# The second routing of a two-stage mixture of experts: logits with tokens in the partitions, the expert chosen on unscaled logits, pads behind the loads

## Chip, cores and metric

One NeuronCore of a Trainium2 chip. The metric is the device time of one execution in microseconds (us), the median of several runs.

## What is computed

Attention with separate softmaxes of q and k gives x, 4608 tokens of 512 values. Then come two mixtures of eight experts each, and both choose one expert for each token. The first leaves tokens with a skip score of zero or less as they are; the second takes every token, and divides by the norm of the token before its router.

```python
def _moe_ref(x, w_skip, w_gate, w1, w2):          # first mixture
    do_compute = x @ w_skip > 0
    xc = x[do_compute]
    logits = xc @ w_gate                           # 512 -> 8
    e_idx = argmax(logits); gate_w = softmax(logits)[e_idx]
    y = gate_w * (relu(xc @ w1[e]) @ w2[e])        # 512 -> 1024 -> 512, by expert
    out[do_compute] = xc + y

def _moe2_ref(x, expert_emb, tau, w1, w2):         # second mixture
    xn = x / (norm(x) + 1e-06)
    en = expert_emb / (norm(expert_emb) + 1e-06)
    logits = xn @ en.T / tau
    expert_idx = argmax(logits); gate_w = softmax(logits)[expert_idx]
    out = gate_w * (relu(x @ w1[e]) @ w2[e])       # by expert
```

## The kernel before

The program has three parts, one behind the other. The first (lines 235 to 794) computes the attention, routes its 4608 tokens and scatters them as rows of 516 floats (512 values, gate, token number) into a table `rows` in memory with sixteen regions: eight for the experts of the first mixture, eight for those of the second. The other two parts are `experts_block(0)` and `experts_block(1)`, the first and the second expert stage.

An expert stage loops over the eight experts, and for each over its tiles of 128 rows; how many there are is read from the counts at run time. In this input the first stage has 31 tiles (5, 1, 1, 4, 1, 5 and 14 for the last two experts), the second 39. The last tile of a region is filled up with pad rows: SP writes 128 rows of pads behind a region's last row (`pad_region`, line 110), and a semaphore `fill` tells that they have landed. SP's loop for an expert first pads the next expert's region (`pad_next`, line 921), then loads the expert's tiles one by one (line 920, 258 KB each, into one buffer `xa`, which is free when PE has transposed it and ACT has copied it into `xring`).

Matmuls run as three products of high and low parts in a reduced float type. PE transposes a tile (line 1173), ACT casts the high part (1054), DVE subtracts for the low part (1285), PE runs 24 matmuls with w1 (`mm1`, 1091, in two halves), ACT applies the ReLU to each half (1068), PE transposes (1122), ACT and DVE split again (1024 `h_parts`, 1215 `h_low`), and PE runs 24 matmuls with w2 (`mm2`, 1110). The stages lag: in one turn of the loop PE transposes tile g, runs mm2 of tile g-2, the transposes of h of tile g-1 and mm1 of tile g.

Each expert's 4 MB of weights come in four chunks. POOL issues the loads, ACT casts the high part of a chunk (1013), DVE or POOL subtract for the low part (877), and then the chunk's buffer is loaded again. In an expert's first tile ACT casts the two chunks of its own w2, in its second and third those of the next expert's w1. An expert of one tile does the latter behind its only tile (`after`).

The first stage also does the second routing, for tile g-2 of each turn. DVE adds the result into x2 (`y_out`, 1228), ACT squares it with a sum (`squares`, 1030), PE transposes x2 (1130) and ACT copies that (1035). PE computes the logits with the router as weights and tokens as columns, so that they lie with experts in the partitions (`logits`, 1138); ACT copies them (1038), PE turns them (`logits_T`, 1144). ACT then copies x2 into `outb` (1041). DVE meanwhile computes the norm by Newton steps (`newton_sqrt`), scales the logits by one over norm and tau (1248), takes the maximum, subtracts it and makes the one-hot row (`route_start`, 1235). In the next turn ACT takes the exponential (`lexp`, 1044), PE counts ranks by two small matmuls between the halves of mm2 (`ranks`, 1147), and DVE adds up the exponentials, writes the gate and computes the row's place (`route_end`, 1260); POOL scatters the row into the second mixture's region. All engines run in the order of their own program; they meet by semaphores.

Of the kernel before, what the change touches and what calls it, by code (L numbers as in the profile page):

```python
# [72 lines left out]
def program(nc, q, k, v, w_skip, w_gate, emb, tau, w1, w2, out):  # L73
    ctx = ExitStack()
    with ctx:
# [94 lines left out]
        lt2 = sb("lt2", [E, P])  # L170
# [627 lines left out]
        NSTEP_1, NSTEP_2 = 21, 8  # L798

        def experts_block(m):  # L800
# [5 lines left out]
                "w1_hi", "w2_hi", "w1_lo", "w2_lo", "x2T", "x2Tc", "ssq", "copied", "lg", "lt", "tb", "diff", "lexp",  # L806
# [105 lines left out]
            with nc.Block() as block:  # L912
                @block.sync
                def _(sp):
# [6 lines left out]
                    def pad_next(e, g):  # L921
# [7 lines left out]
                    tile_loops(sp, pad_next, tile)  # L929
# [66 lines left out]
                def _(act):  # L996
# [36 lines left out]
                    def x2_T(t):  # L1033
# [3 lines left out]
                        act.wait_ge(z["lg"], t + 1)  # L1037
                        nc.scalar.copy(lt2[:, :], ps[0:E, 7, 0:P]).then_inc(z["lt"], 1)

# [4 lines left out]
                    def lexp(t):  # L1044
                        act.wait_ge(z["diff"], t + 1)
                        nc.scalar.activation(le2[:, :], lg2[:, :], ACT.Exp).then_inc(z["lexp"], 1)
# [25 lines left out]
                    if route:  # L1072
                        lag3(None, lexp)
                        lag2(None, squares)
                    lag1(None, h_parts)
                    if route:
                        lag2b(None, x2_T)
# [7 lines left out]
                def _(pe):  # L1085
# [68 lines left out]
                    lag2 = [lagging(pe, 2) for _ in range(5)]  # L1154
# [14 lines left out]
                    def tile(e, t, g, e2):  # L1169
# [12 lines left out]
                        if route:  # L1182
# [14 lines left out]
                    def route_rest():  # L1197
                        if route:
                            for lag, what in zip(lag2[2:], (x2_T, logits, logits_T)):
                                lag(None, what)  # L1200
# [9 lines left out]
                def _(dve):  # L1210
# [24 lines left out]
                    def route_start(t):  # L1235
# [3 lines left out]
                        dve.wait_ge(z["ssq"], t + 1)  # L1239
                        newton_sqrt(dve, st, f["nrm"][:, :], f["ss"][:, :], f["t"][:, :],  # L1240
                                    f["half_s"][:, :], f["half_y"][:, :])
                        st.then(dve.tensor_scalar(f["nrm"][:, :], f["nrm"][:, :], EPS_NORM, None, ALU.add))
                        st.then(dve.reciprocal(f["t"][:, :], f["nrm"][:, :]))
                        st.did(dve.tensor_scalar(f["valid"][:, :], kept[:, TOK:TOK + 1], float(N), None, ALU.is_lt))
                        st.then(dve.tensor_scalar(f["nrm"][:, :], f["t"][:, :], invtau[:, 0:1], None, ALU.mult))
                        st.did(dve.tensor_scalar(f["skip"][:, :], f["valid"][:, :], -PAD_INDEX, PAD_INDEX, ALU.mult, ALU.add))
# [101 lines left out]
```

## Time and profile before

| | before |
|---|---|
| median of 3 runs | 1271.33 us (1270.24 to 1273.96) |
| profiled execution | 1272.03 us, of which 1270.4 us span |
| PE busy | 1115.1 us, 88% |
| PE weight loads busy | 903.0 us, 71% |
| DVE busy | 573.7 us, 45% |
| ACT busy | 498.6 us, 39% |
| POOL busy | 367.6 us, 29% |

The span is the time from the first to the last instruction of one execution on the chip. Attention and first routing take up to some 240 us of it, the first expert stage up to 760 us, the second the rest. PE is the engine of the matmuls, PEld its weight loads, which can run beside matmuls; DVE, ACT, POOL and SP are the vector, scalar, general and synchronization engines, and a q behind a name is the engine's sequencer. A busy share is an average over the three parts; what an edit is worth is read in its own part.

### The profile page before, as it was taken

The numbers are of one execution on the slowest core, as the hardware profiler recorded it, in microseconds if no ns is written. First come the engines' busy times: TensorE is split into PE (matmuls) and PEld (weight loads), VectorE is DVE, ScalarE is ACT, GpSimd is POOL, SyncE is SP. The second block draws the span as 40 slices with busy tenths as digits, with TensorE's granted clock in tenths as the row PEclk, the third lists the DMA queues.
The fourth block names the chain that finished last, engine by engine and source line by source line (L and its number), as shares of the span: only waits on it lengthen the run. The fifth ranks groups of instructions, "written<-read, shape, count | busy, mean of one in ns | idle before, by whom it ended". The sixth has DMA issues, their size and how long they took to land. (4 is left out here: it accounts for less than half of the span.)

```text
span 1270.4 us, 25584 instructions
## 1 busy us (share of the span) xinstructions
PE 1115.1 (88%) x5796; PEld 903.0 (71%) x5797; DVE 573.7 (45%) x1682; ACT 498.6 (39%) x826; POOL 367.6 (29%) x304
## 2 busy tenths in 40 slices
PE   4787685199779989999999948999999999999995
PEld 4776684177557667777777736888888888888884
DVE  4467678045656566464655542221323232123331
ACT  3445352143454544443543314223334332244342
POOL 3114664320453251130400003003232320043343
PEclk9988897599889989999999978999999999999998
DMA  7547412432444153041321014211424231123420
GB/s 300 214 165 271 153 76 80 171 126 98 149 146 159 58 196 126 26 150 61 128 66 33 25 43 140 74 50 53 170 68 151 74 136 41 54 78 147 179 98 15
DMA packets 45339, 144.60 MB, mean 114 GB/s; under 512 B 6455, under 2 KB 7479, under 8 KB 43264
## 3 DMA queue, kind: packets, MB, share of 16 engines
q0 software_dynamic: 24800, 89.01, 19.5%
q1 hardware_dynamic: 19296, 55.23, 12.7%
q8 instruction: 12, 0.20, 0.1%
q10 hardware_dynamic: 1216, 0.04, 0.1%
q14 instruction: 15, 0.12, 0.0%
HBM read 113.95 MB, written 32.15 MB: 115 GB/s over the span
## 5 line engine op out<-in xcount | busy, mean ns | idle before, releaser
L1091 PE MATMUL ps<-wts,xs 128*128 x1680 | 439.7, 410 | 27.7 <-DVE xs L1285 27.7
L1110 PE MATMUL ps<-wts,hs 128*128 x1680 | 413.4, 400 | 3.3 <-DVE hs L1215 2.8
L1091 PEld LDWEIGHTS ps<-wts,xs 128*128 128x128 f32 x1680 | 310.4, 192 | 99.8 <-issue 36.0
L1110 PEld LDWEIGHTS ps<-wts,hs 128*128 128x128 f32 x1680 | 308.5, 188 | 71.9 <-issue 5.4
L877 POOL TENSOR_TENSOR wts<-stage,wts 128x2048 f32 x32 | 149.0, 4658 | 98.5 <-ACT wts L1013 98.3
L1024 ACT CAST hs<-ps 128x1024 fp32r<-128x1024 f32 x70 | 70.5, 1007 | 193.4 <-PE ps L1122 193.4
L1285 DVE TENSOR_TENSOR xs<-ps,xs 128x512 fp32r<-128x512 f32 x70 | 48.2, 689 | 209.7 <-ACT xs L1054 209.7
L973 POOL DMA_INDIRECT out<-outb,idx x39 | 47.5, 1218 | 310.8 <-DVE outb L1232 304.2
L1068 ACT ACTIVATE hr<-ps 128x512 f32<-128x512 f32 x140 | 81.5, 594 | 122.6 <-PE ps L1091 122.6
L1215 DVE TENSOR_TENSOR hs<-ps,hs 128x1024 fp32r<-128x1024 f32 x70 | 85.7, 1224 | 76.6 <-ACT hs L1024 76.6
L1013 ACT CAST wts<-stage 128x2048 f32 x62 | 116.3, 1908 | 2.1 <-issue 1.8
L877 DVE TENSOR_TENSOR wts<-stage,wts 128x2048 f32 x30 | 81.5, 2726 | 39.7 <-ACT wts L1013 39.7
L968 POOL DMA_INDIRECT rows<-outb,idx x31 | 31.7, 1024 | 218.7 <-DVE idx L1277 198.7
L1231 DVE CAST idx<-xring x39 | 6.0, 154 | 175.1 <-PE ps L1110 174.8
L1030 ACT ACTIVATE sq<-x 128x512 bf16<-128x512 f32 x31 | 19.6, 631 | 163.1 <-DVE x L1228 163.1
L206 POOL DMA_DIRECT2D stage<-in_w x60 | 45.5, 758 | 128.2 <-DVE wts L877 105.4
L1173 PE MATMUL ps<-ident,xa 128*128 128x128 f32 x280 | 43.2, 278 | 39.7 <-DMA xa<-rows 37.5
L1122 PE MATMUL ps<-ident,hr 128*128 128x128 f32 x560 | 72.6, 273 | 0.5 <-ACT hr L1068 0.5
L1122 PEld LDWEIGHTS ps<-ident,hr 128*128 128x128 f32 x560 | 65.3, 140 | 10.4 <-ACT hr L1068 1.0
L1173 PEld LDWEIGHTS ps<-ident,xa 128*128 128x128 f32 x280 | 34.7, 142 | 51.0 <-DMA xa<-rows 37.7
L1054 ACT CAST xs<-ps 128x512 fp32r<-128x512 f32 x70 | 41.0, 586 | 52.4 <-PE ps L1173 46.9
L545 PE MATMUL ps<-kvn,w_high_place 128*128 128x164 f32 x256 | 50.4, 350 | 2.4 <-DVE lgh L690 2.4
(173 smaller groups left out, 1097.1 us busy)
## 6 DMA issues: line engine op xcount, KB each, us to landing
stage<-in_w POOLq DMA_DIRECT2D x60, 1024.0 KB, 5.7
xa<-rows SPq DMA_DIRECT2D x70, 258.0 KB, 2.7
kT<-in_k SPq DMA_DIRECT2D x8, 1152.0 KB, 5.1
vb<-in_v SPq DMA_DIRECT2D x8, 1024.0 KB, 7.5
w_high_place<-in_q SPq DMA_DIRECT2D x6, 768.0 KB, 9.0
w_low_place<-in_q SPq DMA_DIRECT2D x6, 768.0 KB, 6.5
rows<-padrow SPq DMA_DIRECT2D x16, 258.0 KB, 3.5
stage<-in_w SPq DMA_DIRECT2D x4, 1024.0 KB, 9.4
```

The source lines that it names most:

```text
L545: i = nc.tensor.matmul(ps[:, bank, at:at + 2 * SLOT], eqT[g % 2][:, r * P:(r + 1) * P], kvn[:, low % 2, r, :], start=True, stop=True)
L877: eng.tensor_tensor(chunk_of(1, e, c), stage[:, c * WCH:(c + 1) * WCH], chunk_of(0, e, c).bitcast(F32), ALU.subtract).then_inc(z[w + "_lo" ...
L973: pool.indirect_dma_start(out, bass.IndirectOffsetOnAxis(ap=idx2[:, par:par + 1], axis=0), outb[:, par, 0:D], None, bounds_check=last_row, ...
L1013: nc.scalar.copy(chunk_of(0, e, c), stage[:, c * WCH:(c + 1) * WCH]).then_inc(z["w1_hi" if c < 2 else "w2_hi"], 1)
L1024: nc.scalar.copy(hs[:, 0, :, :], ps[:, 3:5, :].rearrange("p a (c t) -> p (a c) t", t=P)).then_inc(z["hs_hi"], 1)
L1068: nc.scalar.activation(hr[:, half * 512:(half + 1) * 512], ps[:, 1 + half, :], ACT.Relu).then_inc(z["relu"], 1)
L1091: i = nc.tensor.matmul(ps[:, 1 + half, :], xs[:, a, c, :], wts[:, bass.ds(par, 1), w, c * F + half * 512:c * F + half * 512 + 512].rearran ...
L1110: i = nc.tensor.matmul(ps[:, 5, :], hs[:, a, c, :], wts[:, bass.ds(par, 1), w, KC * F + c * D:KC * F + (c + 1) * D].rearrange("p o n -> p ...
L1122: i = nc.tensor.transpose(ps[:, 3 + c // 4, (c % 4) * P:(c % 4 + 1) * P], hr[:, c * P:(c + 1) * P], ident[:, :])
L1173: i = nc.tensor.transpose(ps[:, 0, c * P:(c + 1) * P], xa[:, c * P:(c + 1) * P], ident[:, :])
L1215: dve.tensor_tensor(hs[:, 1, :, :], ps[:, 3:5, :].rearrange("p a (c t) -> p (a c) t", t=P), hs[:, 0, :, :].bitcast(F32), ALU.subtract).the ...
L1285: dve.tensor_tensor(xs[:, 1, :, :], ps[:, 0, :].rearrange("p (c t) -> p c t", t=P), xs[:, 0, :, :].bitcast(F32), ALU.subtract).then_inc(z[ ...
```

## The change

- `logits` now has the transposed tokens as weights and the router's eight columns moving, so that the result has tokens in the partitions. It lies in eight columns of the same PSUM bank, behind the sixteen of the ranks. `logits_T`, ACT's copy `lt2` and their semaphores go.
- The expert is chosen on unscaled logits: the maximum is taken and subtracted straight from PSUM. One over norm and tau becomes the `scale` of the exponential, whose sum ACT gives with `accum_out`. DVE's scaling and sum go, and `route_end` waits for the ranks first.
- Behind the loop ACT runs `h_parts` before `squares`.
- SP pads the next expert's region behind the loads of an expert, not ahead of them. This holds in both expert stages.

```diff
-        NSTEP_1, NSTEP_2 = 21, 8
+        NSTEP_1, NSTEP_2 = 19, 7
+        LG = 2 * E
...
-                    tile_loops(sp, pad_next, tile)
+                    tile_loops(sp, None, tile, pad_next)
...
                         nc.scalar.copy(x2T[:, :, :], ps[:, 6, :].rearrange("p (c t) -> p c t", t=P)
                                        ).then_inc(z["x2Tc"], 1)
-                        act.wait_ge(z["lg"], t + 1)
-                        nc.scalar.copy(lt2[:, :], ps[0:E, 7, 0:P]).then_inc(z["lt"], 1)
-
                         free(t)
...
                     def lexp(t):
                         act.wait_ge(z["diff"], t + 1)
-                        nc.scalar.activation(le2[:, :], lg2[:, :], ACT.Exp).then_inc(z["lexp"], 1)
+                        act.wait_ge(z["scale"], t + 1)
+                        nc.scalar.activation(le2[:, :], lg2[:, :], ACT.Exp, scale=f["nrm"][:, 0:1],
+                                             accum_out=f["sum"][:, :]).then_inc(z["lexp"], 1)
...
                         lag3(None, lexp)
-                        lag2(None, squares)
                     lag1(None, h_parts)
                     if route:
+                        lag2(None, squares)
                         lag2b(None, x2_T)
...
                         pe.wait_ge(z["x2Tc"], t + 1)
-                        pe.wait_ge(z["idx"], t)
+                        pe.wait_ge(z["diff"], t)
                         for c in range(KC):
-                            i = nc.tensor.matmul(ps[0:E, 7, 0:P], router[:, c, E:2 * E], x2T[:, c, :],
+                            i = nc.tensor.matmul(ps[:, 7, LG:LG + E], x2T[:, c, :], router[:, c, E:2 * E],
                                                  start=(c == 0), stop=(c == KC - 1))
                         i.then_inc(z["lg"], 1)
 
-                    def logits_T(t):
-                        pe.wait_ge(z["lt"], t + 1)
-                        nc.tensor.matmul(ps[:, 7, 0:E], lt2[:, :], ident[0:E, 0:E], start=True,
-                                         stop=True).then_inc(z["tb"], 1)
-
                     def ranks(t):
                         pe.wait_ge(z["hot"], t + 1)
+                        pe.wait_ge(z["idx"], t)
...
                             lag2[3](g, logits)
-                            mm1(g, par, 1, range(2, 3))
-                            lag2[4](g, logits_T)
-                            mm1(g, par, 1, range(3, KC))
+                            mm1(g, par, 1, range(2, KC))
...
                         dve.wait_ge(z["ssq"], t + 1)
+                        dve.wait_ge(z["lexp"], t)
                         newton_sqrt(dve, st, f["nrm"][:, :], f["ss"][:, :], f["t"][:, :],
...
-                        dve.wait_ge(z["tb"], t + 1)
-                        st.then(dve.tensor_scalar(lg2[:, :], ps[:, 7, 0:E], f["nrm"][:, 0:1], None, ALU.mult))
-                        st.then(dve.tensor_reduce(f["max"][:, :], lg2[:, :], AX, ALU.max))
-                        dve.tensor_scalar(lg2[:, :], lg2[:, :], f["max"][:, 0:1], None, ALU.subtract).then_inc(z["diff"], 1)
+                        dve.tensor_scalar(f["nrm"][:, :], f["t"][:, :], invtau[:, 0:1], None, ALU.mult).then_inc(z["scale"], 1)
+                        dve.wait_ge(z["lg"], t + 1)
+                        st.then(dve.tensor_reduce(f["max"][:, :], ps[:, 7, LG:LG + E], AX, ALU.max))
+                        dve.tensor_scalar(lg2[:, :], ps[:, 7, LG:LG + E], f["max"][:, 0:1], None, ALU.subtract
+                                          ).then_inc(z["diff"], 1)
...
+                        dve.wait_ge(z["rank"], t + 1)
+                        st.did(dve.tensor_tensor(pos2[:, :], ps[:, 7, 0:E], base[:, E:NR], ALU.add))
+                        st.then(dve.tensor_tensor(base[:, E:NR], ps[:, 7, E:2 * E], base[:, E:NR], ALU.add))
+                        st.then(dve.tensor_tensor(pos2[:, :], pos2[:, :], hot2[:, :], ALU.mult))
+                        dve.wait_ge(z["copied"], t + 1)
+                        st.did(dve.tensor_copy(ob[:, TOK:ROW], kept[:, TOK:ROW]))
                         dve.wait_ge(z["lexp"], t + 1)
-                        st.then(dve.tensor_reduce(f["sum"][:, :], le2[:, :], AX, ALU.add))
-                        st.then(dve.tensor_scalar(f["sum"][:, :], f["sum"][:, :], EPS, None, ALU.add))
...
+                        st.did(dve.tensor_scalar(f["sum"][:, :], f["sum"][:, :], EPS, None, ALU.add))
                         st.then(dve.tensor_reduce(f["pos"][:, :], pos2[:, :], AX, ALU.add))
+                        st.then(dve.reciprocal(ob[:, GATE:GATE + 1], f["sum"][:, :]))
```

## Rows read from the trace of the kernel before

**Rows 1.** Busy by stretch: us, then each engine's (records), PEclk, DMA share, GB/s.

```profile
600.00:650.00 50.00, 50.00 (x261) 38.78 (x259) 30.09 (x117) 25.14 (x41) 15.87 (x10) 1.00 0.35 118
780.00:1250.00 470.00, 470.00 (x2255) 385.12 (x2254) 136.14 (x162) 169.20 (x214) 126.93 (x76) 1.00 0.29 99
```

**Rows 2.** PE timeline inside a first-stage tile: start, duration, engine, line, records.

```profile
385.05 1.64 PE L1091 MATMUL ps<-wts,xs 128*128 x6
386.61 1.04 PE L1138 MATMUL ps<-x2T,router 128*8 128x128 f32 x8
387.58 0.96 PE L1091 MATMUL ps<-wts,xs 128*128 x3
388.48 0.38 PE L1144 MATMUL ps<-ident,lt 8*128 8x8 f32 x2
388.79 0.97 PE L1091 MATMUL ps<-wts,xs 128*128 x3
389.59 0.60 PE L1173 MATMUL ps<-ident,xa 128*128 128x128 f32 x4
```

**Rows 3.** Waits, 300 to 700 us: waiter <- releaser: total us, times, longest.

```profile
ACT lt L1038 <- PE ps L1138: 44.4, 25, 1.8
...
PE ps L1091 <- DVE xs L1285: 22.9, 3, 7.6
```

**Rows 4.** Timeline of an expert with one tile and its successor's start.

```profile
320.05 0.59 ACT L1035 COPY x2T<-ps 128x512 f32<-128x512 f32 x1 [1.45 <-PE ps L1130]
...
322.82 0.62 ACT L1041 COPY outb<-x 128x512 f32 x1 [0.15 <-issue]
323.35 3.71 ACT L1013 CAST wts<-stage 128x2048 f32 x2
...
330.16 8.80 DVE L877 TENSOR_TENSOR wts<-stage,wts 128x2048 f32 x2 [5.12 <-ACT wts L1013]
...
339.98 5.26 PE L1091 MATMUL ps<-wts,xs 128*128 x12 [7.64 <-DVE xs L1285]
```

**Rows 5.** Timeline of the end of the first stage.

```profile
734.49 0.99 ACT L1024 CAST hs<-ps 128x1024 fp32r<-128x1024 f32 x1
...
741.02 0.10 PEld L1149 LDWEIGHTS ps<-hot,before 128*128 128x128 bf16 x1 [0.42 <-DVE hot L1256]
...
752.19 0.21 DVE L1277 TENSOR_SCALAR idx<-f_pos,f_skip 128x1 f32 x1
```

**Rows 6.** Chain of waits at the second stage's start: start, us, what.

```profile
759.23 0.04 SPq L923
...
760.67 0.03 SPq L826
...
761.10 2.80 DMA xa<-rows
```

**Rows 7.** SP's lines at the first stage's start: durations, first and last start; landing.

```profile
L823 SPq SEQ_ASSERT  x1: 18/18/18, 240.4 to 240.4; - x1
...
L920 SPq FUSED_REGOPS  x1: 132/132/132, 242.6 to 242.6; - x1
...
DMA to landing us min/median/max: 3.4/3.4/3.4
```

**Rows 8.** Timeline of PE's weight loads around line 523 (attention part).

```profile
47.45 1.00 PEld L523 LDWEIGHTS ps<-router,w_low_place 128*128 128x128 f32 x8
48.28 0.51 PEld L532 LDWEIGHTS ps<-ident,w_high_place 128*128 128x128 f32 x4
```

**Rows 9.** Line 523: ns of one weight load, min/median/max.

```profile
L523 PEld LDWEIGHTS ps<-router,w_low_place x64: 190/192/338, 28.0 to 197.8; 128*128 128x128 f32 x64
```

**Rows 10.** Timeline of PE's weight loads at the ranks, line 1149.

```profile
282.48 0.10 PEld L1149 LDWEIGHTS ps<-hot,before 128*128 128x128 bf16 x1 [0.28 <-issue]
...
282.52 0.53 PEld L1110 LDWEIGHTS ps<-wts,hs 128*128 128x128 f32 x3
```

**Rows 11.** Line 1030: ns of the accumulator read behind an ACT sum.

```profile
L1030 ACT ACTIVATION_READ_ACCUMULATOR sq<-x x31: 185/187/188, 272.4 to 746.0; 128x1 f32 x31
```

More of the change, by code:

```diff
@@ L169, in program @@
         sq2 = sb("sq2", [P, D], BF16)
-        lt2 = sb("lt2", [E, P])
         xring = sb("xring", [P, 4, ROW])
@@ L805, in experts_block @@
                 "xa", "x_T", "xs_hi", "xs_lo", "keep", "mm2", "y", "h_T", "hs_hi", "hs_lo", "mm1", "relu",
-                "w1_hi", "w2_hi", "w1_lo", "w2_lo", "x2T", "x2Tc", "ssq", "copied", "lg", "lt", "tb", "diff", "lexp",
+                "w1_hi", "w2_hi", "w1_lo", "w2_lo", "x2T", "x2Tc", "ssq", "copied", "lg", "scale", "diff", "lexp",
                 "hot", "rank", "idx", "dve", "dve2", "cnt", "fill", "fill_C")}
@@ L920, in tile, with pad_next @@
                         sp.dma_start(xa[:, :], rows[bass.ds((m * E + e) * CAP + t * P, P), :]).then_inc(z["xa"], 16)
-                    def pad_next(e, g):
+                    def pad_next(e, n):
                         with sp.If(e < E - 1):
@@ L1153, in _ @@
                     lag1 = lagging(pe, 1)
-                    lag2 = [lagging(pe, 2) for _ in range(5)]
+                    lag2 = [lagging(pe, 2) for _ in range(4)]
                     lag3 = lagging(pe, 3)
@@ L1198, in route_rest @@
                         if route:
-                            for lag, what in zip(lag2[2:], (x2_T, logits, logits_T)):
+                            for lag, what in zip(lag2[2:], (x2_T, logits)):
                                 lag(None, what)
@@ L1239, in route_start @@
                         dve.wait_ge(z["ssq"], t + 1)
+                        dve.wait_ge(z["lexp"], t)
                         newton_sqrt(dve, st, f["nrm"][:, :], f["ss"][:, :], f["t"][:, :],
                                     f["half_s"][:, :], f["half_y"][:, :])
+                        st.did(dve.tensor_scalar(f["valid"][:, :], kept[:, TOK:TOK + 1], float(N), None, ALU.is_lt))
                         st.then(dve.tensor_scalar(f["nrm"][:, :], f["nrm"][:, :], EPS_NORM, None, ALU.add))
+                        st.did(dve.tensor_scalar(f["skip"][:, :], f["valid"][:, :], -PAD_INDEX, PAD_INDEX, ALU.mult, ALU.add))
                         st.then(dve.reciprocal(f["t"][:, :], f["nrm"][:, :]))
-                        st.did(dve.tensor_scalar(f["valid"][:, :], kept[:, TOK:TOK + 1], float(N), None, ALU.is_lt))
-                        st.then(dve.tensor_scalar(f["nrm"][:, :], f["t"][:, :], invtau[:, 0:1], None, ALU.mult))
-                        st.did(dve.tensor_scalar(f["skip"][:, :], f["valid"][:, :], -PAD_INDEX, PAD_INDEX, ALU.mult, ALU.add))
-                        dve.wait_ge(z["tb"], t + 1)
-                        st.then(dve.tensor_scalar(lg2[:, :], ps[:, 7, 0:E], f["nrm"][:, 0:1], None, ALU.mult))
-                        st.then(dve.tensor_reduce(f["max"][:, :], lg2[:, :], AX, ALU.max))
-                        dve.tensor_scalar(lg2[:, :], lg2[:, :], f["max"][:, 0:1], None, ALU.subtract).then_inc(z["diff"], 1)
+                        dve.tensor_scalar(f["nrm"][:, :], f["t"][:, :], invtau[:, 0:1], None, ALU.mult).then_inc(z["scale"], 1)
[3 more added lines that the diff above has]
+                                          ).then_inc(z["diff"], 1)
                         dve.wait_ge(z["diff"], t + 1)
@@ L1264, in route_end @@
                         ob = outb[:, bass.ds(t & 1, 1), :].rearrange("p o n -> p (o n)")
-                        dve.wait_ge(z["lexp"], t + 1)
-                        st.then(dve.tensor_reduce(f["sum"][:, :], le2[:, :], AX, ALU.add))
-                        st.then(dve.tensor_scalar(f["sum"][:, :], f["sum"][:, :], EPS, None, ALU.add))
-                        dve.wait_ge(z["copied"], t + 1)
-                        st.did(dve.reciprocal(ob[:, GATE:GATE + 1], f["sum"][:, :]))
-                        st.did(dve.tensor_copy(ob[:, TOK:ROW], kept[:, TOK:ROW]))
-                        dve.wait_ge(z["rank"], t + 1)
-                        st.then(dve.tensor_tensor(pos2[:, :], ps[:, 7, 0:E], base[:, E:NR], ALU.add))
-                        st.did(dve.tensor_tensor(base[:, E:NR], ps[:, 7, E:2 * E], base[:, E:NR], ALU.add))
-                        st.then(dve.tensor_tensor(pos2[:, :], pos2[:, :], hot2[:, :], ALU.mult))
+                        dve.wait_ge(z["rank"], t + 1)
[4 more added lines that the diff above has]
+                        st.did(dve.tensor_copy(ob[:, TOK:ROW], kept[:, TOK:ROW]))
+                        dve.wait_ge(z["lexp"], t + 1)
+                        st.did(dve.tensor_scalar(f["sum"][:, :], f["sum"][:, :], EPS, None, ALU.add))
                         st.then(dve.tensor_reduce(f["pos"][:, :], pos2[:, :], AX, ALU.add))
+                        st.then(dve.reciprocal(ob[:, GATE:GATE + 1], f["sum"][:, :]))
                         dve.tensor_scalar(idx2[:, bass.ds(t & 1, 1)], f["pos"][:, :], f["skip"][:, 0:1], None, ALU.add
```

## The prediction

> **What bounds the kernel now.** I read the busy shares by stretch first. From 600 to 650 us (first expert stage, long experts) and from 780 to 1250 us (second expert stage) PE is busy for the whole stretch at a granted clock of 1.00, which is 2.4 GHz, while DVE and ACT are busy about half of the time or less [rows 1]. So in both stages PE's instruction stream sets the time, and an instruction taken off PE there is time gained at full price. A tile of the second stage has 60 matmul records (24+24+8+4), so 470 us at 2255 records are 37.6 tiles of 12.5 us; the change leaves PE's stream there alone. Then I read the PE timeline of one tile of the first stage [rows 2], and the list of waits for 300 to 700 us [rows 3], which shows where PE is not the bound: three times it waits 7.6 us for the low part of x. The timeline of all engines around one of these says why [rows 4]. Last come the two places where PE stands idle by construction: the end of the first stage [rows 5] and the start of both [rows 6, 7].
>
> **The change, part by part.** The sum is made against the profiled execution: 1272.03 us, of which 1270.4 are span; it lies 0.7 above the median of the runs, 1271.33.
>
> *Logits on PE.* From the first of the six matmuls ahead of the logits to the next tile's transposes PE takes 389.59 - 385.05 = 4.54 us: 1.56 for six matmuls and the gap behind them, 0.97 for the logits (eight records), 0.90 for three matmuls and a gap, 0.31 for logits_T, 0.80 for the last three [rows 2]. Three matmuls without a gap are 0.70 (six take 1.56 with one). After the change it is 1.56 + X + 0.70 + 0.80 = 3.06 + X, so a tile gains 1.48 - X, X being the new logits: 128x128 fp32 loaded as weights, 8 columns moved, eight records. The trace of before holds nearly this form: L523 loads 128x128 fp32 and moves 17 columns, and its eight loads follow each other in 48.28 - 47.45 = 0.83 us [rows 8]. Bounds: upwards, each load's own duration of 192 ns, if no load ran beside the matmul before it, gives 1.54 [rows 9]; downwards, the two bf16 pairs with 8 columns at L1149 and L1150 pass in 0.04, which gives 0.16 for eight [rows 10]. I take 0.83, the row with the same type and shape of weights: 0.65 a tile, between -0.06 and 1.32.
>
> The Trainium skill speaks against this: "TensorE: Matmul & The Clock Gate", Part 3, "The mechanism", says that a weight load overlaps a running matmul only in other row groups, and "LDWEIGHTS (loading the stationary operand)" prices it by its columns, 107 ns for 128. With the floor of 25 ns that Part 1 gives for a short matmul eight would be about 1.06 (an estimate from that page), and the time about 1249. The row differs: 0.83 for eight is 104 ns for load and matmul together [rows 8].
>
> Of 31 tiles of this stage two have their logits behind the loop. The loop holds 29; in three the next tile waits for x's low part (below), so 26 gain at PE: 26 x 0.65 = 16.9 us.
>
> *The wait on ACT.* ACT stands 1.8 us in each tile for the logits, 25 times in this stretch, to copy them [rows 3]; behind it are queued the copy into outb, the casts of the next weights and the two ReLUs. The wait and the copy go. In long experts this is worth nothing: ACT has half of its time free [rows 1]. In experts of one tile it decides. There the outb copy starts at 322.82, the casts of four weight chunks follow from 323.35 on, DVE's two low parts take 8.80 from 330.16 on, and behind them on DVE's queue stands x's low part, for which PE waits until 339.98 [rows 4]. Without the wait the outb copy starts right behind the copy of x2T, 320.05 + 0.59 + 0.25 of issue = 320.9, which is 1.9 us earlier; casts, low parts, weight loads and PE's restart follow. What is late next is the same chain, shorter, so the tile gains 1.9 in place of 0.65. Between 0 (another input of the chain is late) and 2.1 (no issue time). Three times: 5.7 us.
>
> *DVE.* One scaling and one reduction per tile go; the maximum and the subtraction now read PSUM. All is hidden in long experts, since DVE is busy 30 of 50 us [rows 1]. route_end now waits for the ranks at its head instead of in its middle; queued behind it is y_out, which needs the second half of mm2 that follows the ranks on PE, so this wait ends before y_out could start. ACT gets an accumulator read of 0.19 us with the exponential [rows 11], hidden in its free half; uncovered it would cost 31 x 0.19 = 5.9.
>
> *End of the first stage.* Here latency counts. h_parts starts at 734.49 behind 0.8 us of squares; the change puts it ahead, so DVE's chain behind it (h_low, route_start) starts about 0.8 earlier, and PE's wait of 0.42 for the one-hot rows goes [rows 5]. PE's own way there is shorter by logits_T and its gap, 0.5 [rows 2]. Sum 0.9. The last chain, up to the index at 752.19, loses about three DVE instructions of 0.2 (its last takes 0.21 [rows 5]): 0.6. Together 1.5, between 0.5 and 2.6.
>
> *Pads behind the loads.* At the start of the second stage SP spends 760.67 - 759.23 = 1.44 us on issuing a pad before the first x load, which lands in 2.80 at 763.9, when PE starts [rows 6]. This goes whole. At the start of the first stage the same step lies between 240.4 and 242.6, 2.2 us, of which I leave 0.3 (in the second stage 0.43 lie between the pad's end and the load [rows 6]), and the load lands in 3.4 with the pad in front of it on the same queue [rows 7]; without it I take 2.8 as in the other stage. Gain 1.4 + 1.9 + 0.5 = 3.8, between 2.8 and 4.5. At later experts the pad is issued behind an x load and the next expert's first load waits until it has landed. Landings take 2.8 to 3.4 [rows 6, 7], and that load waits for ACT's copy of the tile before anyway, about a tile of 12.5 us or more later, so it costs nothing; without that cover it would be some 3 us for each of 14 experts.
>
> Sum: 16.9 + 5.7 + 1.5 + 3.8 = 27.9. 1272.0 - 27.9 = 1244.1, and less the 0.7 that this execution lies above the median: **1243.4 us**.
>
> **Rivals.** *A. Weight loads are not hidden.* If a load of 128 fp32 columns does not run beside a matmul of 8 columns, X is 1.54 and the 26 tiles gain nothing (1243.4 + 26 x 0.71 = 1262). For it: L523's rows are 192 ns long [rows 9]; and PE's next matmul of 512 columns no longer hides its own load behind a long one. Against: their spacing, 104 ns [rows 8]. The rule of the Trainium skill above is a milder form of it.
>
> *B. The single-tile experts do not shrink.* The 1.9 us are lost if the casts then wait for weights still on their way, or if DVE's two low parts, 8.80 us here, take longer still: 1243.4 + 5.7 = 1249. For it: a chunk's buffer is loaded anew only when its low part is done, and short experts leave little time for that. Against: ACT went from the outb copy into the casts without a pause, so those weights had landed [rows 4].
>
> *C. The stalls also keep the clock.* After the 7.6 us wait twelve matmuls take 5.26 us [rows 4] where six with a gap take 1.56 at 2.4 GHz [rows 2], so about 2.3 are lost to 1.2 GHz. If waits of 7.6 - 1.9 + 0.65 = 6.4 us left the clock up, 3 x 2.3 more come back: 1236. Against: the wait is still most of what it was.
>
> *D. Slower: the clock falls inside the tile.* The logits become eight weight loads with hardly any columns moved. If the granted clock fell to 1.2 GHz behind them, twelve matmuls would cost 2.3 us more in each of 29 tiles: 1243.4 + 67 = 1310. It decides from 27.9 / 29 = 0.96 us a tile on. Against: the stretch of [rows 1] has such short steps in every tile (logits_T, ranks) and a granted clock of 1.00, and no row shows a fall without PE standing idle first.
>
> *E. No gain.* PE's stream is stretched elsewhere by what is taken out (semaphores arrive later than the shorter stream wants them): within 3 us of 1271. The gaps of PE there are 0.2 [rows 2], so there is little room for it.
>
> **How the numbers follow.** Forecast (1240 to 1247) 0.66, A in part or whole 0.11, B 0.10, C 0.06, D 0.03, E 0.04. The range 1237 to 1256 takes in the forecast, B, most of C, A in part, and X from 0.7 to 1.1; whole A, D and E are left out. A measurement of this kernel can tell about 0.3%, 3.8 us, from no change: faster 0.93 (forecast, A, B, C), same 0.04 (E), slower 0.03 (D).
>
> **What the next profile would show.** Right: eight logits records with 128x128 weights in 0.8 to 0.9 us, no logits_T, the tile of the first stage 0.6 to 0.7 shorter; no ACT wait for logits; PE's three waits for x at about 6.4 us; SP's first load of each stage 1.4 to 2 us earlier; the second stage's tile at 12.5 as before. Wrong: loads 190 ns apart; the three waits at 7 us or more; a first-stage window with a clock below 1.00 and PE not idle; a new PE wait ahead of the logits or the ranks, or of the first tile of an expert for its x load.

## The result, and the profile after

The changed kernel takes 1250.62 us (median; 1249.51 to 1251.55) where the kernel before, run beside it, takes 1272.64: a ratio of 0.9823, 95% interval 0.9805 to 0.984. That is 22.0 us less. The time lies inside the range, 7 us above the forecast. The profiled execution has a span of 1248.3 us against 1270.4, so 22.1 us are to be found in the traces.

The first view is the waits of PE from 300 to 700 us, after (waiter, releaser, total us, times, longest). It answers to [rows 3].

```profile
PE ps L1090 <- DVE xs L1277: 16.9, 3, 6.4
PE ps L1144 <- DVE hot L1250: 7.4, 6, 1.6
PE ps L1129 <- DVE x L1221: 2.8, 3, 0.9
PE ps L1109 <- issue: 2.0, 6, 0.4
```

The three waits for x's low part are shorter, 16.9 us in place of 22.9. The other three lines are new: PE now waits six times for the one-hot rows of the second routing, three times for y, and each wait for the one-hot rows has an issue gap behind it. ACT's wait for the logits is in no line any more. The next view is PE's timeline of one tile, after; it answers to [rows 2].

```profile
403.53 1.03 PE L1121 MATMUL ps<-ident,hr 128*128 128x128 f32 x8
404.32 3.04 PE L1090 MATMUL ps<-wts,xs 128*128 x12
...
407.55 1.63 PE L1090 MATMUL ps<-wts,xs 128*128 x6
409.02 0.95 PE L1137 MATMUL ps<-router,x2T 128*128 128x8 f32 x8
409.83 1.65 PE L1090 MATMUL ps<-wts,xs 128*128 x6
411.32 0.60 PE L1168 MATMUL ps<-ident,xa 128*128 128x128 f32 x4
...
417.51 1.03 PE L1121 MATMUL ps<-ident,hr 128*128 128x128 f32 x8
```

The new logits (L1137) occupy PE from 409.02 to 409.83, 0.81 us for eight, and no second product stands behind them. From one L1121 to the next a tile takes 417.51 - 403.53 = 13.98 us; before, it took 14.75. The second expert stage is as it was (windows of after: us, busy time and records of PE, PEld, DVE, ACT, POOL, then PEclk, DMA share, GB/s; [rows 1] of before):

```profile
600.00:650.00 50.00, 48.99 (x263) 39.95 (x261) 32.02 (x122) 22.12 (x41) 9.26 (x8) 1.00 0.32 114
780.00:1225.00 445.00, 445.00 (x2136) 364.71 (x2135) 128.14 (x154) 162.03 (x204) 120.93 (x71) 1.00 0.28 96
```

In the second line 445 us at 2136 records are 35.6 tiles of 12.5 us. In the first line PE is no longer busy throughout: one microsecond in 50 is missing, at a granted clock of 1.00, which is 2.4 GHz. Nearly all of it is one of the three waits for y:

```profile
604.94 0.66 PE L1129 MATMUL ps<-ident,x 128*128 128x128 f32 x4 [0.92 <-DVE x L1221]
```

The next view shows what makes such waits: all engines around the first wait for the one-hot rows, after, and then three later places.

```profile
316.16 3.71 ACT L1013 CAST wts<-stage 128x2048 f32 x2
...
318.11 0.17 DVE L1247 SCALAR_TENSOR_TENSOR hot<-lg,rev 128x8 bf16<-128x8 f32 x1
...
318.42 4.60 POOL L877 TENSOR_TENSOR wts<-stage,wts 128x2048 f32 x1 [6.67 <-ACT wts L1013]
318.53 4.53 DVE L1250 TENSOR_SCALAR hot<-hot,f_hmax,f_valid 128x8 bf16<-128x8 bf16 x1
...
323.12 0.18 PE L1144 MATMUL ps<-hot,before 128*128 128x8 bf16 x1 [1.07 <-DVE hot L1250]
...
365.46 4.58 POOL L877 TENSOR_TENSOR wts<-stage,wts 128x2048 f32 x1 [4.94 <-ACT wts L1013]
365.89 4.18 DVE L1247 SCALAR_TENSOR_TENSOR hot<-lg,rev 128x8 bf16<-128x8 f32 x1
370.30 0.29 DVE L1250 TENSOR_SCALAR hot<-hot,f_hmax,f_valid 128x8 bf16<-128x8 bf16 x1
...
372.21 3.96 DVE L1262 TENSOR_TENSOR pos<-pos,hot 128x8 f32<-128x8 f32 x1
...
525.00 4.80 DVE L1264 COPY outb<-xring  x1 [0.43 <-DVE pos L1262]
525.13 4.63 POOL L877 TENSOR_TENSOR wts<-stage,wts 128x2048 f32 x1
```

An instruction of DVE on 128x8 elements (L1250) takes 4.53 us here and 0.29 us at 370.30. In the slow case it lies beside POOL's low part of a weight chunk (L877, 4.60 us) and ends with it. The same befalls L1247, L1262 (beside a low part from 371.53 to 376.13) and the copy at L1264. The copy's record begins 0.13 us ahead of POOL's and is long all the same, so where both start that close, the starts of the records do not tell which engine was first. Each of the six waits for the one-hot rows comes while POOL makes w2's low parts for an expert's first tile: three times an expert of several tiles, three times an expert of one tile, the first view above among these. The three waits for y follow 8 us behind one of the former. In the kernel before, the same two instructions stood in the other order (its timeline at the same expert; ACT's copy at 322.82 and casts at 323.35 are in [rows 4]):

```profile
324.75 0.29 DVE L1256 TENSOR_SCALAR hot<-hot,f_hmax,f_valid 128x8 bf16<-128x8 bf16 x1
325.62 4.63 POOL L877 TENSOR_TENSOR wts<-stage,wts 128x2048 f32 x1 [9.80 <-ACT wts L1013]
```

There the last step of the one-hot began 0.87 us before POOL did. POOL begins when ACT's first cast is done, and ACT, which no longer waits 1.8 us for the logits, casts earlier. Counted from the start of ACT's copy of x2T (320.05 before [rows 4], 315.15 after), POOL begins 2.3 us earlier and the last step of the one-hot 1.3 us. So that step now falls 0.11 us behind POOL's start in place of 0.87 us ahead of it.

### The profile page after: what moved, and what is told of

It is laid out like the page before. It is cut to its first block and busy times, and to the rows that moved or that the text cites. A ratio compares the mean times of both kernels' runs of the same rounds, so it can differ in the third digit from the quotient of the medians.

```text
span 1248.3 us, 25306 instructions
## 1 busy us (share of the span) xinstructions
PE 1090.3 (87%) x5734; PEld 905.2 (73%) x5735; DVE 591.0 (47%) x1620; ACT 494.0 (40%) x826; POOL 367.0 (29%) x304
## 5 line engine op out<-in xcount | busy, mean ns | idle before, releaser
L1090 PE MATMUL ps<-wts,xs 128*128 x1680 | 431.8, 408 | 21.7 <-DVE xs L1277 21.7
L877 POOL TENSOR_TENSOR wts<-stage,wts 128x2048 f32 x32 | 148.5, 4640 | 75.3 <-ACT wts L1013 75.1
L1277 DVE TENSOR_TENSOR xs<-ps,xs 128x512 fp32r<-128x512 f32 x70 | 48.3, 690 | 201.3 <-ACT xs L1053 200.5
L877 DVE TENSOR_TENSOR wts<-stage,wts 128x2048 f32 x30 | 81.5, 2725 | 22.2 <-ACT wts L1013 17.7
L1121 PE MATMUL ps<-ident,hr 128*128 128x128 f32 x560 | 72.6, 273 | 0.5 <-ACT hr L1067 0.5
L1121 PEld LDWEIGHTS ps<-ident,hr 128*128 128x128 f32 x560 | 65.3, 140 | 10.5 <-ACT hr L1067 1.0
```

The costliest lines, as they stand in the source:

```text
L877: eng.tensor_tensor(chunk_of(1, e, c), stage[:, c * WCH:(c + 1) * WCH], chunk_of(0, e, c).bitcast(F32), ALU.subtract).then_inc(z[w + "_lo" ...
L1090: i = nc.tensor.matmul(ps[:, 1 + half, :], xs[:, a, c, :], wts[:, bass.ds(par, 1), w, c * F + half * 512:c * F + half * 512 + 512].rearran ...
L1121: i = nc.tensor.transpose(ps[:, 3 + c // 4, (c % 4) * P:(c % 4 + 1) * P], hr[:, c * P:(c + 1) * P], ident[:, :])
L1277: dve.tensor_tensor(xs[:, 1, :, :], ps[:, 0, :].rearrange("p (c t) -> p c t", t=P), xs[:, 0, :, :].bitcast(F32), ALU.subtract).then_inc(z[ ...
```

## Experiments

My theory was: POOL's low part holds up VectorE's small instructions, and the change lets it start ahead of the one-hot in the tiles where weights are split. The rival was that DVE's new order (maximum and subtraction from PSUM, ranks waited for at the head of route_end) makes the one-hot late, whatever POOL does. Two kernels take away POOL's early start in two ways. Each experiment was run beside executions of its own of the kernel before, and its ratio is to these.

**GpSimd waits for the one-hot.** The changed kernel, with POOL held until the one-hot of two tiles back is written:

```diff
+                    lag_hot = lagging(pool, 2)
+                    def hot_done(t):
+                        pool.reg_mov(ready, t + 1)
+                        pool.wait_ge(z["hot"], ready)
 ...
                         lag(g, scatter)
+                        if route:
+                            lag_hot(g, hot_done)
                         at_tile(e, t)
```

> Edit: in the first stage POOL waits for the one-hot row of tile g-2 before it starts on the weight chunks of turn g; nothing else changes. Theory (POOL's low parts, which start some 2 us earlier in the changed kernel, hold a memory port that DVE's small instructions between SBUF operands need): the hot instruction takes 0.3 us everywhere, PE's six waits for it (1.0 to 1.6 us each, with 0.3 of issue behind them) go, and so do most of the three waits for y_out of 0.9 us. That is 7.4 us in the first tiles of the long experts, and about 1 us in the second single-tile expert: about 1242.5 us, against 1250.6. Rival (hot is late because DVE now reads the logits from PSUM and works in another order): POOL's start is not its cause, the waits stay, and the time is 1250.6 or a little longer.

Measured: 1242.24 us (1242.05 to 1246.45), a ratio of 0.9757 (0.9711 to 0.9804) to the kernel before. All of PE's waits from 300 to 700 us, and the timeline at the same expert:

```profile
PE ps L1097 <- DVE xs L1284: 23.5, 3, 7.9
```

```profile
319.61 0.29 DVE L1257 TENSOR_SCALAR hot<-hot,f_hmax,f_valid 128x8 bf16<-128x8 bf16 x1
320.55 4.64 POOL L877 TENSOR_TENSOR wts<-stage,wts 128x2048 f32 x1 [7.69 <-DVE hot L1257]
...
324.06 9.78 DVE L877 TENSOR_TENSOR wts<-stage,wts 128x2048 f32 x2 [4.16 <-ACT wts L1020]
```

The one-hot takes 0.29 us again, the waits for it and for y are gone, and 8.4 us are won (0.9757 against 0.9823 by the ratios, the same 8.4 us) although DVE's instructions and their order are those of the changed kernel. The rival falls. Where the 7.4 us lay I had put wrongly: three of the six waits were in experts of one tile, not in long ones. Nor are all of DVE's instructions free of POOL: the product of positions and one-hot rows is still held for 1.42 to 2.31 us at four places (0.17 elsewhere), but no wait of PE follows from it. The price is seen too: DVE's two low parts end later, and the three waits for x are back at 23.5 us.

**ScalarE waits for the logits again.** The changed kernel, with the wait back and without the copy that stood behind it:

```diff
                                        ).then_inc(z["x2Tc"], 1)
+                        act.wait_ge(z["lg"], t + 1)
                         free(t)
```

> Edit: ACT waits for the logits again before it copies x2 into outb, as in the kernel before, but has nothing to copy there. All else is as changed. Theory: ACT's casts and POOL's low parts start 1.7 us later, behind the one-hot row, so PE's waits for it go (7.4 us back in the long experts); but the three waits for x behind single-tile experts grow by 1.8, 0.8 and 1.8 us. Together about 1247.5. Rival (DVE's new order): PE's waits for the one-hot row stay and the waits for x grow: about 1255.

Measured: 1246.42 us (1243.39 to 1248.24), ratio 0.9791 (0.9739 to 0.9842). Its timeline at the same expert, and all of PE's waits from 300 to 700 us:

```profile
316.90 0.29 DVE L1251 TENSOR_SCALAR hot<-hot,f_hmax,f_valid 128x8 bf16<-128x8 bf16 x1
...
318.89 4.63 POOL L877 TENSOR_TENSOR wts<-stage,wts 128x2048 f32 x1 [8.76 <-ACT wts L1013]
```

```profile
PE ps L1091 <- DVE xs L1278: 27.1, 3, 9.1
```

With casts later, POOL comes behind the one-hot again and no wait for it is left. The waits for x grow to 27.1 us, more than before the change, and by 10.2 us over the changed kernel where I had expected 4.4; the three intervals that hold them grow by 6.6. So the removed wait did two things at once: it shortened the three single-tile experts, and it brought the collision into six first tiles of experts, and through y into the next tile of three. Its interval overlaps that of the changed kernel; the theory rests here on the waits, which it named, more than on the 4 us.

**Pads alone.** The kernel before with the pads moved behind the loads and nothing else:

```diff
-                    tile_loops(sp, pad_next, tile)
+                    tile_loops(sp, None, tile, pad_next)
```

> Edit: the kernel before, with the pads behind the x loads and no other part of the change. Expected from the two traces: PE's first transpose comes 2.9 us earlier behind the first pad at the start of the first stage and 1.4 to 1.8 at the start of the second, in all 4.5 us (the prediction said 3.8), and nothing else moves: about 1268.1. Rival: the later pads delay first loads of experts, and part of the 4.5 is given back.

Measured: 1269.54 us (1267.63 to 1271.57) against 1274.68, ratio 0.9965 (0.9942 to 0.9987), 4.5 us less by the interval's middle. All of PE's waits from 300 to 700 us:

```profile
PE ps L1091 <- DVE xs L1285: 22.9, 3, 7.6
PE ps L1173 <- issue: 2.2, 7, 0.3
```

From the issue of the first pad to PE's first transposes it takes 18.18 us where the kernel before took 21.00, and from the last index of the first stage to those of the second 10.42 in place of 11.76: 4.2 us. The waits are those of before to a tenth: at the later experts the moved pads cost nothing.

**The end of the first stage.** The changed kernel with the squares ahead of h_parts again behind the loop:

```diff
                         lag3(None, lexp)
+                        lag2(None, squares)
                     lag1(None, h_parts)
                     if route:
-                        lag2(None, squares)
                         lag2b(None, x2_T)
```

> Edit: the changed kernel with squares ahead of h_parts again behind the loop of the first stage. Read in the trace, from the start of the last tile's h transposes behind the loop to the end of the last index of the stage. If the order is what shortened the end of the stage, this stretch is about 0.8 us longer than the 18.9 us of the changed kernel; if logits_T and the scaling did it, it stays.

Measured, in a single execution: 1252.05 us. From the start of the last L1121 to the start of the last index it takes 20.16 us where the changed kernel takes 18.66, 1.5 more. The rows of its timeline, and a window there:

```profile
717.24 4.58 PE L1109 MATMUL ps<-wts,hs 128*128 x12
...
720.32 0.29 DVE L1250 TENSOR_SCALAR hot<-hot,f_hmax,f_valid 128x8 bf16<-128x8 bf16 x1
```

```profile
716.00:722.00 6.00, 5.82 (x23) 4.50 (x24) 4.00 (x25) 0.91 (x4) 0.00 (x0) 0.72 0.00 0
```

The one-hot, counted from that L1121 at 712.67, is 0.75 us later than in the changed kernel (7.65 against 6.90), as expected. The 1.5 cannot be put down to the order alone: in this execution the granted clock from 716 to 722 us is 0.72, and twelve matmuls take 4.58 us where the changed kernel's took 3.04 at 1.00. Nor does that clock go with this order alone. Over the first 12 us of this stretch the mean granted clock is 0.86 here, and 0.86 too in three other experiments, which keep the changed kernel's order (ScalarE waits again; all low parts on DVE; logits later); there the stretch takes 19.77, 19.34 and 19.76 us. In the experiment in which GpSimd waits it is 0.72, and the stretch takes 21.32 us. In the changed kernel it is 1.00, and in all three kernels with the old logits (before, pads alone, old logits earlier), with 19.55, 19.55 and 19.90 us. Beside the three at 0.86 this kernel is 0.4 to 0.8 us longer; so much the order is worth here, by one execution of each. Why the clock falls there in five of the six executions with the new logits stays open: in the changed kernel's, in which it holds, PE waits the same 0.21 and 1.34 us ahead of that point.

**All low parts on DVE in single-tile experts.** The first experiment, and besides: in an expert of one tile DVE makes w2's two low parts as well, and POOL only loads.

```diff
-                        per_tile(e, t, value(g, LAST_G), value(e_regs[1]) if experts else None)
+                        per_tile(e, t, value(g, LAST_G), value(e_regs[1]) if experts else n)
 ...
                     def low_and_load(e, c):
-                        low_part(pool, e, c)
+                        if route:
+                            with pool.If(tiles_now[0] >= 2):
+                                low_part(pool, e, c)
+                        else:
+                            low_part(pool, e, c)
                         load(e, c)
 ...
                             lag2b(g, route_start)
+                            with dve.If(e2 <= 1):
+                                dve.wait_ge(z["w2_lo"], 2 * e)
+                                for c in (2, 3):
+                                    low_part(dve, e, c)
```

With the first line `e2` is, on POOL and DVE, the expert's number of tiles; `tiles_now[0]` holds it on POOL.

> The kernel with GpSimd's wait for the one-hot of two tiles back, and besides: in an expert of one tile VectorE makes w2's two low parts itself (two more subtractions on VectorE), so that GpSimd only loads there. Theory: a VectorE low part takes twice as long (some 4.9 instead of 2.7 us) while GpSimd makes its own, so four of VectorE's alone cost about what two beside GpSimd's cost; weights come no later, VectorE's small chain finds no lock, and TensorE's waits for x behind the three single-tile experts, 7.6 to 7.9 us in the kernel without this, shrink by about 3 us each: some 1233 us. Rival: VectorE's own queue, not the shared port, sets the end of these experts; then four subtractions are as late as two were, the waits stay at 7 to 8 us, and the time is 1242 us or more.

Measured: 1227.39 us (1225.24 to 1229.83), ratio 0.9649 (0.9611 to 0.9686), the fastest of all. Rows of its timeline: ACT's first casts and DVE's low parts in the first of these experts, and PE's start behind the first and the second.

```profile
312.38 3.71 ACT L1027 CAST wts<-stage 128x2048 f32 x2
...
315.41 8.90 DVE L877 TENSOR_TENSOR wts<-stage,wts 128x2048 f32 x4 [0.37 <-issue]
...
325.34 4.44 PE L1104 MATMUL ps<-wts,xs 128*128 x12 [3.24 <-DVE xs L1291]
...
344.97 0.79 PE L1104 MATMUL ps<-wts,xs 128*128 x1 [3.85 <-DVE xs L1291]
```

Four low parts of DVE alone take 8.90 us, where two beside POOL's took 9.78 in the first experiment and 8.80 before [rows 4]. One of them alone takes 2.29 us; my 2.7 was too much. They also start earlier, right behind the one-hot: 3.03 us behind the start of ACT's first cast, where in the first experiment DVE began 6.82 us behind it (324.06 against 317.24), since its two parts were those of the last two chunks that ACT casts. The waits for x fall by 3.8 to 4.7 us, to 3.2 to 3.9, and the three intervals of these tiles (from one transposition of h to the next) from 24.95, 24.31 and 23.65 to 19.02, 20.59 and 19.05: 14.2 us, against the 9 expected. The rival, that DVE's queue alone sets the end, falls. But the port is the smaller part of the gain: in the first of these experts DVE is through 3.8 us earlier by its start and 0.9 by the shorter work, 4.7 in all, as much as the wait for x fell (7.92 to 3.24).

**The borders between experts.** One gain was not in my sum. Before, an interval (again from one transposition of h to the next) in which PE goes from one expert to the next took 15.55 us and every other 14.75. There are six of these, besides a seventh that holds one of the waits for x; three of the six lead into an expert of one tile. After the change they take 13.98 like all others, where POOL does not interfere. Before, a gap stood ahead of the next tile's transposes there; these rows begin with the three matmuls behind the second logits product, L1144:

```profile
307.94 0.97 PE L1091 MATMUL ps<-wts,xs 128*128 x3
309.24 0.63 PE L1173 MATMUL ps<-ident,xa 128*128 128x128 f32 x4 [0.33 <-issue]
```

My reading was that PE's sequencer needs some time to leave one expert's loop and enter the next, and has it when enough matmuls stand behind its last halt. The next kernel leaves three matmuls behind the new logits in place of six:

```diff
-                            mm1(g, par, 1, range(0, 2))
+                            mm1(g, par, 1, range(0, 3))
                             lag2[3](g, logits)
-                            mm1(g, par, 1, range(2, KC))
+                            mm1(g, par, 1, range(3, KC))
```

> The kernel with GpSimd's wait for the one-hot of two tiles back, with the eight logits products behind nine of the twelve matmuls of the second half of the first product instead of behind six: TensorE reaches them with three matmuls left in the tile's queue instead of six. Theory: the first tiles of experts were shortened from 15.55 to 13.98 us because TensorE's sequencer now has six matmuls in its queue while it closes one expert's loop and opens the next; with three that cover is gone, and each interval across a border of experts with more than one tile grows from 13.98 to about 14.8 us, regular tiles staying at 13.98: some 4 to 5 us more, about 1247 us. Rival: the gap came from the old logits themselves (their wait for ScalarE's logits copy), so that all these intervals stay at 13.98 and the time at 1242 us.

Measured: 1242.26 us (1239.83 to 1244.22), ratio 0.9764 (0.9729 to 0.9799). PE's timeline at the same border:

```profile
313.95 0.94 PE L1097 MATMUL ps<-wts,xs 128*128 x3
314.74 0.60 PE L1175 MATMUL ps<-ident,xa 128*128 128x128 f32 x4
```

No gap, and all border intervals stay with the others at 13.97. The theory in this form falls: it is not the number of matmuls behind the logits. What is left is the second product of before (L1144), for which PE's sequencer waits on ACT's copy of the logits. So the kernel before, with both products three matmuls earlier, which leaves six behind the second one:

```diff
-                            mm1(g, par, 1, range(0, 2))
+                            mm1(g, par, 1, range(0, 1))
                             lag2[3](g, logits)
-                            mm1(g, par, 1, range(2, 3))
+                            mm1(g, par, 1, range(1, 2))
                             lag2[4](g, logits_T)
-                            mm1(g, par, 1, range(3, KC))
+                            mm1(g, par, 1, range(2, KC))
```

> The kernel before, with its logits and their second product each three matmuls earlier: behind three and six of the second half of the first product instead of behind six and nine. So six matmuls (1.9 us) instead of three (0.97 us) stand behind the second product, for which TensorE's sequencer waits on ScalarE's copy of the logits. Theory: the first tile of an expert takes 0.80 us more than another one (15.55 against 14.75) because the sequencer, held at that copy until three matmuls are left, has to close one expert's loop and open the next in less time than these take; with six left the 0.80 us go at six borders: 4.8 us less, about 1269 us against 1274, if the logits' operand is copied in time three matmuls earlier, and up to 0.3 us a tile (8 us in all) given back on every tile alike if not. What decides is the difference between first tiles and others: 0.80 goes to 0.1 or less. Rival: the difference is the border's own and what stands behind the second product plays no part: it stays at 0.80, and the time at 1274.

Measured: 1271.78 us (1266.64 to 1273.83), ratio 0.9994 (0.9978 to 1.0011). The time tells nothing; the trace does in part. At a border:

```profile
317.96 1.67 PE L1091 MATMUL ps<-wts,xs 128*128 x6
319.50 0.63 PE L1173 MATMUL ps<-ident,xa 128*128 128x128 f32 x4
320.16 3.06 PE L1110 MATMUL ps<-wts,hs 128*128 x12
```

The gap ahead of L1173 is gone and the border intervals take 15.17 us, 0.37 more than the 14.80 of the others (which wait a little for the operand of the logits). So 0.43 of the 0.80 hang on what stands behind the second product, and both forms that I had named miss: not 0.1, not 0.80. The other 0.37 sit behind L1173 (0.66 us to the second product, 0.35 elsewhere). That they too come from the sequencer's late release by ACT's copy fits, but wasn't tried.

## Why the prediction was right, and where it wasn't

The gains by place, profiled executions, before to after. A tile is counted from one L1122 of before (L1121 after) to the next.

| place | forecast us | measured us | how measured |
|---|---|---|---|
| logits in tiles that PE bounds | 16.9 | 20.0 | 26 intervals x 0.77 (14.75 to 13.98; the last 14.32 to 13.53) |
| borders between experts | 0 | 4.8 | 6 intervals, 0.80 above the others before, 0 after |
| new waits for one-hot rows and y | 0 | -11.4 | 7 intervals above 13.98: four with a wait for the one-hot rows by 1.68 to 1.75 (two of them in experts of one tile), three with a wait for y by 1.48 to 1.51 |
| behind the three single-tile experts | 5.7 | 4.3 | 25.68, 24.04, 24.39 to 23.31, 24.17, 22.30 |
| end of the first stage, in this execution | 1.5 | 0.9 | last L1122 / L1121 to last index: 19.55 to 18.66 |
| pads | 3.8 | 4.7 | first pad to first transposes 21.00 to 18.09; index to transposes 11.76 to 9.97 |
| the rest | 0 | -1.2 | attention -0.9, start of the first stage -0.2, second stage -0.1 |
| sum | 27.9 | 22.1 | spans 1270.4 to 1248.3 |

The attention, which no edit touches, takes from 221.3 to 227.4 us up to the first pad over the nine traces, so single spans differ by several us for nothing; the rows for tiles that PE bounds repeat within 0.05.

The time falls inside the stated range, but not for the reasons of the sum alone: a term of 11.4 us that the sum lacks was met by 7.9 us (borders and logits) that it lacks too or has too small. That is in part luck.

**Logits on PE: right.** 0.81 us for eight against 0.83 from [rows 8]; rival A (1.54) and the 1.06 worked out from the Trainium skill fall with it. The tile gained 0.77 and not 0.65: from 407.55 to 411.32 are 3.77 us, where I had 3.89. Of the 0.12, 0.09 are the gap behind the six matmuls ahead of the logits, which I had kept (1.56) and which is not there (1.47).

**The step that failed** is "DVE: All is hidden in long experts, since DVE is busy 30 of 50 us", with "In long experts this is worth nothing" about ACT's wait. I looked at how much time the engines had free and not at what a shift of 2 us would bring together. Freed of its wait, ACT casts earlier, POOL's 4.6 us start earlier, and the one-hot falls behind POOL's start. PE then waits 1.04 to 1.07 us in each of four intervals that PE otherwise bounds and 0.32 to 0.36 more behind; where an instruction of route_end is hit (the copy L1264 twice, L1262 once), y_out comes late and PE waits 0.92 to 0.93. Two of the four belong to experts of one tile, so 3.5 of the 11.4 us lie where I had looked for a gain, just ahead of the wait for x. The 11.4 us cost more than the term of 5.7 us that the removed wait was to bring. My sentence that route_end's wait "ends before y_out could start" misses the same way: not the wait but the copy behind it, once the product ahead of that copy, made y_out late. Of my own list of what would speak against me, "a new PE wait ahead of the logits or the ranks" is what came.

What the trace says of this mechanism: beside POOL's L877, DVE's L1250 (four times), L1247 and the copy at L1264 (twice each) are held for 4.18 to 4.80 us, and L1262 once for 3.96. Instructions that take one operand from PSUM pass in the middle of it, after:

```profile
449.11 4.62 POOL L877 TENSOR_TENSOR wts<-stage,wts 128x2048 f32 x1 [6.36 <-ACT wts L1013]
452.05 0.69 DVE L1277 TENSOR_TENSOR xs<-ps,xs 128x512 fp32r<-128x512 f32 x1 [2.83 <-ACT xs L1053]
452.82 0.17 DVE L1260 TENSOR_TENSOR pos<-ps,base 128x8 f32<-128x8 f32 x1
...
453.09 0.67 DVE L1262 TENSOR_TENSOR pos<-pos,hot 128x8 f32<-128x8 f32 x1
```

L1277 and L1260 run while POOL's record lasts until 453.73; L1262, with both operands in SBUF, ends at 453.76. The Trainium skill has the rule, in "SBUF — State Buffer", "Who interferes with whom": a second pair of SBUF ports is shared by VectorE and GpSimd as an exclusive lock, taken for a whole instruction, and VectorE needs it with two inputs in SBUF or in a two-port mode. The trace agrees, with 4.53 us where 0.29 is usual.

**Single-tile experts: right in kind, too large by 1.4.** Two tiles gained 2.37 and 2.09, above my 1.9; the one between them gained nothing. The rows of after:

```profile
332.84 4.68 PE L1090 MATMUL ps<-wts,xs 128*128 x12 [5.23 <-DVE xs L1277]
...
347.44 8.83 DVE L877 TENSOR_TENSOR wts<-stage,wts 128x2048 f32 x2 [1.03 <-ACT wts L1013]
...
357.33 4.40 PE L1090 MATMUL ps<-wts,xs 128*128 x12 [6.40 <-DVE xs L1277]
```

In the second one the one-hot was held by POOL (its low part began at 341.25), DVE came to its own low parts only at 347.44, and the 1.9 us were spent (POOL held L1247 there, two steps ahead of the last; in the two others it held the last, L1250, and DVE went on to its low parts at once, at 322.98 and 429.64): rival B in one tile of three, by another cause than I had given it. Rival C did not come: behind the three waits (5.23, 6.40 and 5.26 us) twelve matmuls take 4.68, 4.40 and 5.48 us, where before they took 5.26, 4.45 and 4.75 behind waits of 7.6; they take 3.04 in a tile without a wait. The granted clock was down each time (0.62 in the first of these stretches after, 0.54 before), and its cost does not follow the length of the wait.

**End of the first stage: 0.9 for 1.5, in the one execution that was profiled.** h_parts starts 1.07 us behind the last L1121 in place of 1.85. PE's wait for the one-hot didn't go as I had said:

```profile
720.31 0.10 PEld L1144 LDWEIGHTS ps<-hot,before 128*128 128x128 bf16 x1 [0.48 <-DVE hot L1250]
```

It is 0.48 us in place of 0.42 [rows 5], since PE's own way became shorter as well. The last chain, from y's transposes to the index, lost 0.12 us and not 0.6 (6.70 to 6.58): 0.38 us came off ahead of the ranks, and 0.26 went on behind them, where the reciprocal and the copy now stand. In the five other executions with the new logits this stretch took 19.3 to 21.3 us, for the clock's sake, where before it took 19.55: in them the term is 0.2 at best.

**Pads: right, too small by 0.9.** Chain of waits at the second stage's start, after, to be read against [rows 6]:

```profile
739.01 0.03 SPq L920
...
739.07 2.59 DMA xa<-rows
```

The pad's 1.44 us are gone and the load lands in 2.59 in place of 2.80. Pads alone gave 4.2 us in their trace, and no wait at a later expert.

**Left over.** Rival D didn't come in the tiles: the window of 600 to 650 us shows a granted clock of 1.00. At the end of the stage, where PE waits, the clock did fall in the other executions with the new logits, as the fourth experiment showed. Rival E named the kind of loss that came, semaphores that arrive later than PE's shorter stream wants them; but it looked for it at the gaps of PE, and at the size of the whole gain. What came is 11.4 us, through two other engines.

## What to carry to other kernels

A wait that costs nothing where it stands may still hold other work in its order: before taking it out, look at what the waiting engine triggers next, and what that will then lie beside. Where VectorE and GpSimd both work from SBUF, a tiny VectorE instruction on the critical chain can last as long as GpSimd's instruction beside it (4.53 us for 0.29 here), so the long GpSimd work is best started behind the short chain, or given to VectorE itself where that chain is the bound. Here the first brought 8 us and the second another 15, as much as the change itself; in the second most came from starting the work earlier, the smaller part from the port.

## What the runs showed of the hardware that I had not expected

Four subtractions of 128x2048 on DVE alone took 8.90 us; two of them beside two of POOL's took from 8.79 to 10.46 over the runs. One alone takes 2.29 us on DVE and 4.6 on POOL. Handing half of that work to the second engine showed no saving there.

At the border from one turn of the outer loop to the next PE lost 0.80 us (0.28 to 0.33 of it as a gap) where three matmuls stood behind a product that waited for ACT, 0.37 with six behind it, and nothing with three behind a product without such a wait. That it is PE's sequencer that needs this time is my reading; no run shows it apart.
